# Fused short convolution and rational feed-forward on one core: reordering the first tile and splitting the last group into chunks

### Which function is being tuned?

```python
# attention-like convolution: x (4, 4096, 192), weight_gen (4, 4096, 8, 7)
w = np.exp(weight_gen - max); w = w / (sum(w) + 1e-9)
out = np.einsum('bshk,bskhg->bshg', w, x_unf)     # 7 shifted tokens, 8 heads of 24
x = out.reshape(16384, 192)
# feed-forward with a rational activation, d_ff 2048
h = x @ w_in                                      # 192 -> 2048
P = a[0] + a[1]*h + a[2]*h**2 + a[3]*h**3
Q = 1.0 + abs(b[0])*abs(h) + abs(b[1])*h**2
return (P / (Q + 1e-6)) @ w_out                   # 2048 -> 192
```

### What does the change do?

- TensorE runs 15 products of the identity before the first transposes. The w_in loads are issued after the first softmax subtraction.
- In tile 0, ScalarE takes the absolute values and squares of group 0 by chunk, with the w_in pieces between them instead of ahead of them. The copies of tile 1's operand come after group 2's squares instead of ahead of group 0's inversion.
- GpSimd makes five instead of six of tile 1's products ahead of group 0; it also subtracts w_in's piece 0 and multiplies the third tile's taps, both VectorE's before. Its convolution steps in tile 0 are dealt to the groups differently: the last two come behind group 5.
- TensorE runs group 2's product between the fourth and the fifth transposed product of tile 1.
- In the last tile, the denominator of the last group goes by chunk through ScalarE and GpSimd, and VectorE makes the gate of the group before between the two numerator operations of the last group.

```diff
+WARMUPS = 15
@@ sync
             load_taps(0, 0)
             load_x(0, 0)
+            sp.wait_ge(pre_sub, 1)
             load_wi(0)
             load_x(1, 1)
             load_wi(1)
             load_wi(2)
-            sp.wait_ge(pre_sub, 1)
@@ gpsimd
-            for k in range(TAPS - 1):
+            for k in range(TAPS - 2):
                 second_product_of(k)
...
+            def last_denominator(g):
+                for n in range(GROUP_CHUNKS[GROUPS - 1]):
+                    cols = slice(n * COLS, (n + 1) * COLS)
+                    pool.wait_ge(last_abs_ready, n + 1)
+                    pool.tensor_scalar(slot(beta, g)[:, cols], slot(den, g)[:, cols], absb[:, 1:2], absb[:, 0:1],
+                                       ALU.mult, ALU.add).then_inc(last_beta_by_pool, 1)
+                    pool.wait_ge(last_beta_by_pool, n + 1)
+                    pool.tensor_tensor(slot(den, g)[:, cols], slot(den, g)[:, cols], slot(beta, g)[:, cols],
+                                       ALU.mult).then_inc(last_q_by_pool, 1)
...
-            FIRST_STEPS_OF = (range(0), range(0, 4), range(4, 8), range(8, 11), range(11, CONV_STEPS - 1), range(0))
+            FIRST_STEPS_OF = (range(0), range(0, 3), range(3, 6), range(6, 9), range(9, 11), range(11, CONV_STEPS - 1))
+            def first_wi_lo_piece():
+                units = PIECE_UNITS[0]
+                pool.wait_ge(wi_hi_ready, 1)
+                pool.wait_ge(h_ready, len(PIECE_GROUPS[0]))
+                pool.tensor_tensor(wi_lo[:, :, units], wi_raw(0), wi_hi[:, :, units].bitcast(F32),
+                                   ALU.subtract).then_inc(first_wi_lo_ready, 1)
@@ tile
                     if first and q == 0:
-                        second_product_of(TAPS - 1)
+                        for k in range(TAPS - 2, TAPS):
+                            second_product_of(k)
+                    if first and q == 1:
+                        first_wi_lo_piece()
...
                             if first:
+                                pool.wait_ge(pre_inv, 3)
+                                pool.tensor_tensor(per_head(taps[0]), per_head(taps[0]), over_taps(tap_inv[0]),
+                                                   ALU.mult).then_inc(pre_taps, 1)
@@ scalar
-            for piece in range(1, PIECES):
-                wi_hi_piece(piece)
-            act.wait_ge(pre_sub, 3)
-            tap_exp(taps[0], pre_exp)
+            def first_chunks():
+                for n in range(GROUP_CHUNKS[0]):
+                    last = n == GROUP_CHUNKS[0] - 1
+                    cols = slice(n * COLS, (n + 1) * COLS)
+                    if last:
+                        act.wait_ge(h_ready, 1)
+                    else:
+                        act.wait_ge(first_chunk_ready, n + 1)
+                    absolute = act.activation(slot(den, 0)[:, cols], h_of(0)[:, cols], ACT.Abs, scale=absb[:, 0:1])
+                    if last:
+                        absolute.then_inc(abs_ready, 1)
+                    if n == 0:
+                        act.wait_ge(root_ready, 1)
+                    square = act.activation(slot(beta, 0)[:, cols], h_of(0)[:, cols], ACT.Square, scale=root[:, 2:3])
+                    if last:
+                        square.then_inc(square_ready, 1)
+                    else:
+                        wi_hi_piece(n + 1)
+                    if n == 1:
+                        act.wait_ge(pre_sub, 3)
+                        tap_exp(taps[0], pre_exp)
@@ tile
-                    if first and q == INVERT_LAG:
-                        hi_part0(1, 1, ops[:, 0, :])
-                        first_hi_part1(1, 1, ops[:, 1, :])
...
+                    if first and q == 2:
+                        hi_part0(1, 1, ops[:, 0, :])
+                        first_hi_part1(1, 1, ops[:, 1, :])
                     act.activation(slot(num, g), h_of(q), ACT.Identity, ...)
+                    if first and q == 0:
+                        wi_hi_piece(3)
@@ vector
             wi_lo_piece(1)
+            wi_lo_piece(2)
             pre_softmax_end(2, 0)
...
                     if first and q == 2:
-                        wi_lo_piece(3)
+                        second_denominator()
+                        lo_part0(1, ops[:, 0, :], 3)
+                        first_lo_part1(1, ops[:, 1, :], 4)
...
+                    if isinstance(t, int) and t == TILES - 1 and q == GROUPS - 1:
+                        gate_of(i - 1, place(odd, q, 1), True)
...
-                    if first and q == 3:
-                        dve.wait_ge(h_ready, 2)
-                        wi_lo_piece(0)
...
-            gate_of(last - 1, place((TILES - 1) % 2, GROUPS - 2), True)
@@ tensor
-                adding_transposes(second_prod, second_products)
+                adding_transposes(second_prod, second_products, range(4))
                 for q in range(2, GROUPS):
                     pe.wait_ge(h_used, q - 1)
                     first_product(q, 0, True)
+                    if q == 2:
+                        adding_transposes(second_prod, second_products, range(4, TAPS))
...
             pe.wait_ge(ident_ready, 2)
+            for n in range(WARMUPS):
+                pe.matmul(hps[:, 0, 0:P], ident[:, :], ident[:, :], start=True, stop=True)
             adding_transposes(first_prod, first_conv)
```

More of the change, by code:

```diff
@@ L175, in conv_rational_ffn @@
         wi_lo_ready = sem("wi_lo_ready")
+        first_wi_lo_ready = sem("first_wi_lo_ready")
+        first_chunk_ready = sem("first_chunk_ready")
         pre_max = sem("pre_max")
@@ L215, in conv_rational_ffn @@
         inv_q_ready = sem("inv_q_ready")
+        last_abs_ready = sem("last_abs_ready")
+        last_beta_by_pool = sem("last_beta_by_pool")
         last_q_by_pool = sem("last_q_by_pool")
+        last_ln_ready = sem("last_ln_ready")
         last_inv_ready = sem("last_inv_ready")
@@ L382, in group @@
                     wait_q(pool, t if q >= BETA_RING else t - 1, (q - BETA_RING) % GROUPS)
+                g = place(odd, q)
+                if isinstance(t, int) and t == TILES - 1 and q == GROUPS - 1:
+                    last_denominator(g)
+                    return
                 pool.wait_ge(abs_ready, GROUPS * t + q + 1)
                 pool.sem_inc(pool_passed, 1)
-                g = place(odd, q)
                 pool.tensor_scalar(slot(beta, g), slot(den, g), absb[:, 1:2], absb[:, 0:1],
@@ L387, in group @@
                                    ALU.mult, ALU.add).then_inc(beta_by_pool, 1)
-                if isinstance(t, int) and t == TILES - 1 and q == GROUPS - 1:
-                    pool.wait_ge(beta_by_pool, (GROUPS - len(DMA_GROUPS)) * TILES + 1)
-                    pool.tensor_tensor(slot(den, g), slot(den, g), slot(beta, g), ALU.mult).then_inc(last_q_by_pool, 1)
-            STEPS_OF = (range(0, 3), range(3, 5), range(5, 7), range(7, 9), range(9, 11), range(11, CONV_STEPS - 1))
-            FIRST_STEPS_OF = (range(0), range(0, 4), range(4, 8), range(8, 11), range(11, CONV_STEPS - 1), range(0))
+            def last_denominator(g):
[7 more added lines that the diff above has]
+                                       ALU.mult).then_inc(last_q_by_pool, 1)
@@ L525, in tile @@
                         act.wait_ge(gate_ready, i - RING + 1)
[L526 to L529, removed]
+                    if not (first and q == 0):
+                        act.wait_ge(h_ready, i + 1)
+                    if first and q == 0:
+                        first_chunks()
+                    elif by_dma(t, q):
                         act.activation(slot(den, g), h_of(q), ACT.Abs, scale=absb[:, 0:1]).then_inc(abs_ready, 1)
@@ L533, in tile @@
                         act.activation(slot(beta, g), h_of(q), ACT.Square, scale=root[:, 2:3]).then_inc(square_ready, 1)
+                    elif isinstance(t, int) and t == TILES - 1 and q == GROUPS - 1:
+                        for n in range(GROUP_CHUNKS[q]):
+                            cols = slice(n * COLS, (n + 1) * COLS)
+                            act.activation(slot(den, g)[:, cols], h_of(q)[:, cols], ACT.Abs).then_inc(last_abs_ready, 1)
                     else:
                         act.activation(slot(den, g), h_of(q), ACT.Abs).then_inc(abs_ready, 1)
+                    if first and q == 2:
+                        hi_part0(1, 1, ops[:, 0, :])
+                        first_hi_part1(1, 1, ops[:, 1, :])
                     act.activation(slot(num, g), h_of(q), ACT.Identity, scale=coef[:, 3:4],
                                    bias=coef[:, 2:3]).then_inc(lin_ready, 1)
+                    if first and q == 0:
+                        wi_hi_piece(3)
                     if q == EVACUATE_AT and not first:
@@ L549, in _ @@
             invert(GROUPS * last + GROUPS - 2, last, place(last % 2, GROUPS - 2))
-            wait_q(act, last, GROUPS - 1)
             g = place(last % 2, GROUPS - 1)
-            act.activation(slot(den, g), slot(den, g), ACT.Ln, bias=1.0 + 1e-6).then_inc(ln_ready, 1)
```

(34 more changed lines are left out.)

### What did one profiled run look like?

One profiled execution on the slowest core, in us unless ns is written; L12 is line 12 of the kernel. 1 busy time (PEld: TensorE's weight loads), 2 busy tenths in 40 slices (PEclk: granted clock), 3 DMA queues, 4 the chain that ended last, 5 costly groups with the idle time before them and its releaser, 6 DMA issues.

```text
span 1327.7 us, 19249 instructions
## 1 busy us (share of the span) xinstructions
PE 1306.4 (98%) x6943; PEld 1178.7 (89%) x6943; DVE 1184.0 (89%) x854; ACT 1262.7 (95%) x1066; POOL 1062.3 (80%) x684
## 2 busy tenths in 40 slices
PE   7889999999999999999999999999999999999998
PEld 5779999999999999999999999999999999999998
DVE  6979889889899898898998898898898898898886
ACT  4889999999999999999999999999999999999997
POOL 4968888888888888888888888888888888888422
PEclk9999999999999999999999999999999999999999
DMA  7354554544644644644644544545545545444332
GB/s 242 80 126 100 133 121 88 134 116 101 140 104 98 140 112 104 140 90 113 140 101 116 137 88 117 131 100 125 127 88 127 122 100 134 113 86 104 83 74 70
DMA packets 35710, 151.45 MB, mean 114 GB/s; under 512 B 3952, under 2 KB 10864, under 8 KB 35696
## 3 DMA queue, kind: packets, MB, share of 16 engines
q0 software_dynamic: 18288, 99.88, 38.0%
q1 hardware_dynamic: 16976, 51.27, 11.3%
q10 hardware_dynamic: 432, 0.12, 0.0%
HBM read 38.80 MB, written 12.58 MB: 39 GB/s over the span
## 4 chain that ended last, share of the span: by engine, by line
PE 92%; POOL 2%; DMA 2%; ACT 2%; issue 1%; DVE 1%; SPq 0%; POOLq 0%; DVEq 0%; ACTq 0%
PE ops L784 47%; PE hps L774 42%; DMA den<-beta 2%; PE hps L724 1%; POOL conv_row L353 1%; POOL prod L350 1%; PE ops L740 1%; PE ops L745 0%; PE hps L730 0%; DMA xwin<-in_x_windows 0%; ACT den L501 0%; PE hps L757 0%; PE hps L760 0%; ACT den L530 0%; ACT beta L533 0%
## 5 line engine op out<-in xcount | busy, mean ns | idle before, releaser
L784 PE MATMUL ops<-wo,gate 128*128 128x192 f32 x4072 | 694.8, 327 | 7.6 <-DVE gate L655 7.6
L784 PEld LDWEIGHTS ops<-wo,gate 128*128 128x128 f32 x4072 | 672.7, 190 | 26.2 <-DVE gate L655 9.3
L676 DVE TENSOR_TENSOR num<-num,hps 128x1536 f32<-128x1536 f32 (+1 forms) x192 | 301.7, 1571 | 110.7 <-ACT num L536 109.7
L655 DVE SCALAR_TENSOR_TENSOR gate<-num,coef,den 128x1536 f32<-128x1536 f32 x191 | 398.5, 2086 | 1.1
L353 POOL TENSOR_TENSOR conv_row<-conv_row,prod 128x768 f32<-128x768 f32 x150 | 327.2, 2181 | 11.6
L350 POOL TENSOR_TENSOR prod<-xwin,taps 128x768 f32<-128x768 f32 x180 | 326.3, 1813 | 2.7
L679 DVE SCALAR_TENSOR_TENSOR num<-num,coef,hps 128x1536 f32<-128x1536 f32 (+1 forms) x192 | 314.3, 1637 | 6.8
L536 ACT ACTIVATE num<-hps,coef 128x1536 f32<-128x1536 f32 (+1 forms) x192 | 287.3, 1497 | 0.0
L501 ACT ACTIVATE den<-den 128x1536 f32<-128x1536 f32 x191 | 258.4, 1353 | 11.3 <-DMA den<-beta 11.1
L504 ACT ACTIVATE den<-den 128x1536 f32<-128x1536 f32 x191 | 257.2, 1347 | 5.1
L379 POOL DMA_DIRECT2D den<-beta x127 | 112.0, 882 | 163.2 <-ACT beta L533 144.0
(11 more groups left out here) (69 smaller groups left out, 827.9 us busy)
## 6 DMA issues: line engine op xcount, KB each, us to landing
den<-beta POOLq DMA_DIRECT2D x127, 768.0 KB, 5.8
xwin<-in_x_windows SPq DMA_DIRECT2D x32, 960.0 KB, 4.6
out<-out_sb SPq DMA_DIRECT2D x31, 384.0 KB, 5.7
taps_raw<-in_weight_gen SPq DMA_DIRECT2D x31, 112.0 KB, 5.3
wo<-in_w_out SPq DMA_DIRECT2D x1, 1536.0 KB, 11.1
gate<-in_w_in SPq DMA_DIRECT2D x2, 640.0 KB, 9.8
gate<-in_w_in SPq DMA_DIRECT2D x2, 384.0 KB, 11.8
out<-out_sb SPq DMA_DIRECT2D x2, 192.0 KB, 1.9
```

Of the source, the lines that this page charges most:

```text
L655: dve.scalar_tensor_tensor(slot(gate, g), slot(num, g), coef[:, 0:1], slot(den, g), ALU.add, ALU.mult).then_inc(gate_ready, 1)
L676: dve.tensor_tensor(slot(num, g), slot(num, g), h_of(q), ALU.mult).then_inc(num2_ready, 1)
L784: last = pe.matmul(ops[:, j // 2, (j % 2) * D:(j % 2 + 1) * D], gate[:, g % GATE_RING, n * COLS + j * P:n * COLS + (j + 1) * P], wo[:, c, ...
```

### How long did it take before?

| | |
|---|---|
| Time, median of 3 runs | 1329.35 us (1329.28 to 1330.81) |
| The profiled execution's own time | 1329.55 us |
| Its span in the profile | 1327.7 us |
| TensorE (PE) busy | 1306.4 us, 98% |
| ScalarE (ACT) busy | 1262.7 us, 95% |
| VectorE (DVE) busy | 1184.0 us, 89% |
| GpSimd (POOL) busy | 1062.3 us, 80% |

### Faster or slower?

Run time went down by 0.61%.

| Kernel | Time, median | Ratio to the kernel before, 95% interval |
|---|---|---|
| before | 1329.52 us | |
| changed | 1321.79 us (1320.74 to 1322.66) | 0.9939 (0.9923 to 0.9955) |

A forecast was written before the change was run, and what follows sets the result against it. TensorE was taken to bound the kernel; start 2.4, tile 0 5 and end 1.3 sum to 8.7 us, less 0.5 for the clock: 8.2 us, so 1321.2 us, range 1316 to 1326.5.

The forecast's parts named there:

- the end: Last tile: the gate made sooner removes TensorE's wait ahead of the last group but one, gaining 1.3 us.
- the start: Before the first transposes: added identity products bring the faster level forward, so raw products start sooner, gaining 2.4 us.
- tile 0: First tile: earlier squares and inversion of group 0 remove about half of TensorE's 9.0 us of waits, gaining 5 us.
- ScalarE then sets the pace: Tile 0: with GpSimd's accumulating DMAs issued sooner, ScalarE paces the work, some 4 to 5 us ahead of before.
- Whatever tile 0 gains is kept: Between tile 0 and the end TensorE hardly waits, so tile 0's gain, put at 5 us, reaches the total.
- The way to slower: Tile 0: w_in's piece 0 takes GpSimd 4.5 us, delaying every later DMA; about 1333.9 us, chance of slower 0.03.
- What the clock may lose: Deduction from the summed gains for a possible loss of TensorE's clock, no place given: 0.5 us.

### Why was the prediction right in its time, and wrong in its reasons?

The forecast was 8.2 us and the measured gain 7.7. One of its three terms was right (the end), one was not kept (the start), and the largest (tile 0) came another way.

**The main cause** is the new order of GpSimd's convolution steps in tile 0, which keeps an accumulating DMA apart from a load of x. Before the change GpSimd issued the accumulating DMA of tile 0's last group behind all 13 steps of the convolution that it makes for a later tile. The last step also releases a load of x of 960 KB, so the two transfers ran side by side: the DMA, issued at 67.35 us, let ScalarE start the inversion of that group's denominator only at 77.23, and TensorE waited 4.02 us at 83.72. The change moves the last two steps behind that DMA, which is then issued at 60.38, 5.3 us ahead of the load. The one line with the new order of steps, put alone into the kernel before, measured 1322.04 us against 1321.79 for the whole change; the old order put back into the changed kernel measured 1328.22. Holding the load back in the kernel before until the DMA had landed, with the order of steps untouched, measured 1324.36: 5.0 us are the price of the collision, the wait and the slower clock behind it together. The other 2.3 us that the one line gave were not isolated.

**The step that failed: "ScalarE then sets the pace", and tile 0 gives 5 us by its earlier squares.** The prediction had group 0's squares earlier, GpSimd's accumulating DMAs 4 to 5 us sooner with them, and half of TensorE's 9.0 us of waits gone. The squares, the numerator (ending at 23.6 us, forecast 24.0) and the first inversion (30.24, forecast 29 to 30) did come sooner by about as much as forecast. But ScalarE did not set the pace: in the changed kernel it still stood idle for accumulating DMAs, 3.1, 2.3 and 4.0 us long. With the whole change but the old order of GpSimd's steps the kernel took 1328.22 us, 1.3 less than before; that is the size of the end's term, and leaves nothing measurable for the earlier squares and the earlier start. There the first accumulating DMA was issued 4.4 us sooner than before the change, but the next three only 0.4, 0.8 and 1.9 us: behind the first, GpSimd had more to do (w_in's piece, one more product, the taps), and its early start did not reach the DMA that TensorE's last wait hangs on. The prediction looked at TensorE's waits and added them up, without following the last and longest of them back; the chain of waits showed its DMA of 9.86 us all along, where such a DMA took 5.8 us in the median of the whole kernel.

**"Whatever tile 0 gains is kept" was wrong too.** Only what moves the last wait is kept. With the 15 added identity products left out, tile 0's first products started 1.5 us later, yet the kernel took 1321.28 us, no longer than with them. The term of 2.4 us for the start was there at its place (tile 0's first products moved from 17.01 to 14.36; 1.5 of these 2.65 us are the added products', for the rest no run shows the cause, and two executions with the start as before had them at 16.55 and 16.71). It was gone by 85 us: the DMA of tile 1's group 0 was issued sooner but beside the load of x again, took 10.6 us instead of the 9.5 without the added products, TensorE's wait was 2.5 us instead of 1.4, and the 24 products behind it took 5.8 us instead of 4.1. That the added products lengthen the DMA is not shown: with them and the old end it was issued as late as without them and took 10.4 us. With that load held back until the DMA had landed (6.5 us), the changed kernel took 1317.29 us. So the change had 4.5 us more to give, and the collision, which it had moved by one group and not removed, took them back.

**The way to slower**, GpSimd held up by w_in's piece, was covered by the new order: the piece took 3.2 us, forecast 4.5, and lies where the early start shrank from 4.4 to 0.4 us; no run takes it out alone. With the new order of steps the accumulating DMAs behind it were still issued 2 to 7 us sooner than before.

**The end** was right: the wait of 1.3 us ahead of the last group but one went, and with the old end put back the wait returned (1.30 us). The median was 1.3 us longer then, though within the spread of those times.

**What the clock may lose** was set at 0.5 us. Behind the wait of 2.51 us the 24 products took 5.82 us, against 4.17 behind shorter waits: 1.65 us. But the kernel before paid the same behind its wait of 4.02 us (5.85), so the difference of the two is nothing. The changed kernel had a second fall, behind a wait of 2.0 us at 40.21; it lies ahead of the last wait, which may have taken it up, but no run isolates that. The 0.5 us are shown by no run.

The sum came out near by luck, because two errors offset each other: tile 0 gave about 6.4 us instead of 5 (7.7 less the end's 1.3), by the order of GpSimd's steps, and the start gave nothing measurable. What stays open is how the 4.5 us divide over the added products, the earlier squares and VectorE's order: no run held the load back with one of these undone. Nor was the load held back with the new order of steps alone; as that kernel has no wait behind 65.40 us but the one at the end, its trace leaves no wait for it to remove.

### What carries over to other kernels?

Gains at the start of this pipelined kernel counted only as far as they moved the last wait of its busiest engine: follow that wait back first, and ask of each earlier gain whether it moves it. When a DMA that something waits for takes nearly twice its median, look for the transfer that the same program step releases beside it; here, delaying a load that had slack took 4.5 and 5.0 us off, more than the earlier start and the earlier squares, which showed no gain while the collision stood. And before crediting a change of many parts, run its smallest part alone.

### What did the runs show of the hardware?

**Two transfers side by side.** An accumulating DMA of 768 KB took 5.8 and at most 6.5 us, from its issue up to the inversion behind it, with the load held back (in the kernel before and in the changed one), and 9.5 to 11.1 us in five profiles with a load of 960 KB issued within 0.3 us of it, on another queue. With the load 1.4 us ahead (the new order of steps alone) it took 6.9 us. The Trainium skill, "DMA: Bandwidth & Descriptors", section "Queues, rings and completion order", says that each DMA engine takes turns between the queues for which it has work, packet by packet; the long durations agree with that, while the 6.9 us show that an overlap with a load does not always cost as much.

**The clock of TensorE.** The windows of the changed kernel (start:end, length, busy time and instructions of PE, PEld, DVE, ACT and POOL, granted clock, DMA share, GB/s) show it at half, the 1.2 GHz level, behind both long waits:

```profile
42.00:44.00 2.00, 2.00 (x8) 2.00 (x8) 2.00 (x2) 2.00 (x3) 1.92 (x2) 0.50 1.07 209
...
86.00:88.00 2.00, 2.00 (x8) 2.00 (x7) 2.00 (x2) 2.00 (x2) 1.43 (x1) 0.50 1.13 221
```

A wait of TensorE of about 2 us went either way: after 2.00 and 1.98 us at about 40 us into the span the next 24 products took 5.85 us (the changed kernel, and with the load of x held back), after 1.98 and 1.99 us at the same place 4.17 (without the added products, and with the old order of steps), and with the old order of steps also 4.17 behind a wait of 2.16 us at 64.97. One of the four executions of the changed kernel had a granted clock of 1.000 over the whole span and took 1320.74 us, the shortest; the others had 0.997. At the start of the kernel before the transposes took 0.85 us for four and then 0.44, though the granted clock of that stretch is shown as 1.00: there the durations halve, and the column does not show it.
